# Last-layer weight residues on GpSimd, the first expert's ReLUs on ScalarE, and other orders of the work around the first steps, the hand-over and the last layer

## Chip, cores and metric

One Trainium2 chip, and one of its cores. The metric is the device time of one execution in microseconds (us); lower is better. The number given for a kernel is the median of several runs on one chip.

## What is computed

Three layers follow one another; all data are float32.

```python
# attention: B=4, 8 heads, S=576, head_dim 64; local mask (window 32) or strided mask (stride 32)
x = attention(q, k, v)                      # reshaped to (2304, 512)
# first layer: 8 experts, d_ff 1024
P = exp(x @ w_gate - max)                   # (2304, 8)
for _ in range(8):
    P /= P.sum(1, keepdims=True) + 1e-09
    P /= P.sum(0, keepdims=True) + 1e-09
    P *= N / E
for e in range(8):
    out += P[:, e:e+1] * (np.maximum(x @ w1[e], 0.0) @ w2[e])
# last layer: d_ff 1536
xn = x / sqrt(mean(x*x) + 1e-06) * rms_g
g = xn @ w_gate; val = xn @ w_val
out = (g * sigmoid(g) * val) @ w_out
```

## The kernel before, in words

**Arithmetic.** Every float32 operand of the large products is split into a high part (rounded by ScalarE, a `Copy` into a float32r tile) and a low part (operand minus high part, one subtraction). A product of two operands is then three matmuls: high x high, high x low, low x high (L1776 to L1778). On top of that a two by two Strassen-Winograd scheme is used: seven block products (`O_A11`, `O_A12`, `O_S2`, `O_S3`, `O_S1`, `O_S4`, `O_A22`, in this order on TensorE) take the place of eight. The sums of blocks that it needs (T1 to T4 of the activations, S1 to S4 of the weights) are made by GpSimd.

**Steps.** The first layer is 96 steps (`MOE`). A round of six steps (`ROUND`) handles two units of 256 hidden columns for all 2304 tokens, three pairs of 384-token tiles, two steps for each; the place of a step is its number modulo 6. Sixteen rounds ("halves") make eight experts, so the first expert is steps 0 to 11. In each step TensorE interleaves the seven up products of this step with seven down products (`down`) of the two steps before: 84 matmuls. The last layer is steps 96 to 131, twelve for each pair of tiles, each with seven products and some output matmuls (`outputs`).

**Within a step.** After certain products ScalarE copies the PSUM bank `z_bank` out (`snap`, L1085), VectorE adds another bank to the copy (`add`, L1399), and then applies the ReLU, in the first expert alone (`scale`, L1406, in place) and later with the expert's weights (L1409). `keep_c12` (L1425, L1428) does the same for the block that comes straight from PSUM; TensorE's next step may not write `z_bank` before it. GpSimd makes T1 and T3 of this step at its end and T2 and T4 at the beginning of its next turn (`h_sum`, L874). ScalarE makes the high parts (`high`, L1100) and VectorE the low parts (`low`, L1438), in four groups; the group with B11 (`low(s, 0)`) is the first that TensorE's down products need two products into an even step. VectorE also collects the down products from PSUM (`gather`, L1383 and L1390) and makes the low parts of the next weights (`w1_lows` L1310, `wd_low` L1318).

**Order.** Nothing is scheduled at run time: each of the five engines has its list of instructions, written out by hand, and works it off strictly in order; semaphores (`wait_ge`, `then_inc`) link them. So an instruction that waits holds up all that stands behind it on its engine. SyncE issues every DMA, in one list too.

**Weights of the last layer.** Their two parts are prepared during the first layer, in rounds 3 to 14, at places 3 and 4: 24 times SyncE loads half a unit (`load_half`), GpSimd makes four sums (`half_sum`, L862), ScalarE the high part (`half_high`, L1062), VectorE the low part (`half_low`, L1323, 128 x 896), and SyncE writes both to HBM (`keep_half`, L644). The two of a round share one buffer, so the second load waits until the first is written. In SyncE's list `load_plan`, the next round's first weights (`load_w1_apart`, `load_w1` L580, from place 4) and the activations of the next pair (`load_x` L612 and L614, one block after each product, in odd steps) stand behind that.

**Beginning.** In steps 0 and 1 the last pair of x is still being split: `x_high(2, o)` on ScalarE, `x_low(2, o)` on VectorE (L1297), three at the end of step 0 and four in step 1; the gate logits of the last tiles and the first down products come after. Between steps 3 and 10 VectorE also does the eight Sinkhorn passes over P in many small operations (`sinkhorn_rows`, `sinkhorn_cols`); at step 10 the finished P is written to HBM and read back as broadcast rows (`load_plan`, `load_plan_first`).

**Hand-over.** In steps 94 and 95 the sums of squares of the first pair are formed (`square`, `sum_squares`, `square_sums`, `mean_square`, `root` on GpSimd, `norm` on VectorE), then spread by TensorE (`spread_scales`) and applied (`scale_x`, L1462) while the last 14 down products run (`DN_END`), then summed (`x_sums`, L812) and split (`x_high`, `x_low`). For the second and third pair the same happens inside the last layer at steps `SQUARES[p]` (96 and 108) and after, set by `SUMS` and `SPLITS`.

Of the kernel before, what the change touches and what calls it, by code (L numbers as in the profile page):

```python
# [18 lines left out]
DC = DM // P  # L19
# [93 lines left out]

SPLIT_STEPS = [s for s in range(MOE) if split_at(s) is not None]
# [48 lines left out]
SUMS = {p: {SQUARES[p] + 3: (0, 2), SQUARES[p] + 4: (2, 4)} for p in (1, 2)}  # L163
SPLITS = {p: {SQUARES[p] + 5 + i: (2 * i, min(2 * i + 2, 7)) for i in range(4)} for p in (1, 2)}
# [4 lines left out]
def build(nc, q_loc, k_loc, v_loc, q_str, k_str, v_str, gate_w, stream, rms_g, out):  # L169
# [224 lines left out]
    x_ready = sem("x_ready")  # L394
    w1_summed = sem("w1_summed")
# [123 lines left out]

    def w1_block(u, o):  # L520
# [35 lines left out]
    def _(sp):  # L556
# [60 lines left out]
        def keep_x_hi(n, o):  # L617
            sp.wait_ge(x_ready, NPROD * n + o + 1)
            sp.dma_start(kept_xh[n][:, o, :], flat(x_hi[:, n, o]).bitcast(fp32)).then_inc(x_kept[n], 16)

        def keep_x_lo(n, o):
            sp.wait_ge(x_ready, NPROD * n + o + 1)
# [76 lines left out]
        for s in range(MOE):  # L699
# [16 lines left out]
            else:  # L716
# [9 lines left out]
                for o in range(NPROD):  # L726
# [15 lines left out]
            if s == 10:  # L742
# [39 lines left out]
    def _(pool):  # L782
# [25 lines left out]
        def x_sum(n, k):  # L808
            dst, a, b = ((O_T1, O_B12, O_B11), (O_T2, O_B22, O_T1), (O_T3, O_B22, O_B12), (O_T4, O_B21, O_T2))[k]
            if k in (1, 3):  # L810
                pool.wait_ge(x_summed, 4 * n + k)
# [78 lines left out]
        def sum_squares(p):  # L890
            for k, (a, b) in enumerate(((0, 1), (2, 3), (0, 2))):
# [20 lines left out]
        def x_low(n, o):  # L912
            pool.wait_ge(x_hi_done, NPROD * n + o + 1)
            nc.gpsimd.tensor_tensor(flat(x_lo[:, n, o]), flat(x_raw[:, n, o]),
                                    flat(x_hi[:, n, o]).bitcast(fp32), ALU.subtract).then_inc(x_ready, 1)
# [18 lines left out]
        def moe_step(s):  # L934
# [34 lines left out]
        for k in range(4):  # L969
            x_sums(TP, k)  # L970
        for s in range(MOE, STEPS):
            for p in (1, 2):
                if s == SQUARES[p]:
                    sum_squares(p)
                if s == SQUARES[p] + 1:
                    root(p)
                for k in range(*SUMS[p].get(s, (0, 0))):
                    x_sums(TP + p, k)

    @block.scalar  # L980
    def _(act):
# [23 lines left out]
        def x_high(n, o):  # L1005
            if n == TP:
                if o == O_B11:
                    act.wait_ge(prod_done, NPROD * MOE)
                if o in (O_T1, O_T2, O_T3, O_T4):
                    act.wait_ge(x_summed, 4 * n + {O_T1: 1, O_T2: 2, O_T3: 3, O_T4: 4}[o])  # L1010
                else:
                    act.wait_ge(xt_out, {O_B11: 1, O_B21: 1, O_B22: 2}[o])
            elif o == O_B11:
                act.wait_ge(x_summed, 4 * n + 4)
# [77 lines left out]

        def high(s, n):
# [58 lines left out]
        def moe_step(s):  # L1152
# [4 lines left out]
            if place == 0 and s:  # L1157
                next_unit = 2 * hf + 1
            snap(s, 0)
# [6 lines left out]
            if s == 1:  # L1166
                high(0, 1)
                high(0, 2)
            high(s, 0)
# [4 lines left out]
            if place == 1:  # L1174
                if hf == 0:
                    wd_high(hf, O_A11)
                wd_high(hf, O_S3)
            if place == 2:
                wd_high(hf, O_S1)
            snap(s, 2)  # L1180
            if s == 0:
                for o in range(3):
# [7 lines left out]
            if place == 1:  # L1190
                wd_high(hf, O_A22)
# [4 lines left out]
            if split_at(s) is not None:  # L1196
                half_high(split_at(s))
            if s == 4:
# [7 lines left out]
            if s == SQUARES[0]:  # L1206
                for c in range(4):
                    square(0, c)
# [3 lines left out]
        def last_layer_step(s):  # L1212
            q = s - MOE
            snap(s, 0)
            if q:
# [24 lines left out]
        for o in range(NPROD):  # L1240
# [6 lines left out]
    def _(dve):  # L1247
# [44 lines left out]
        def x_low(n, o):  # L1292
            if o == O_B11 and n != TP or o in (O_T2, O_T1) and n == TP:
                dve.wait_ge(x_summed, 4 * n + 4)
# [25 lines left out]

        def half_low(i):
            dve.wait_ge(half_hi_done, i + 1)
            nc.vector.tensor_tensor(half_lo[:], half_raw[:], half_hi[:].bitcast(fp32), ALU.subtract)\  # L1323
                .then_inc(half_ready, 1)
# [76 lines left out]
        def scale(s, o):  # L1401
# [3 lines left out]
            if expert_of(s) == 0:  # L1405
                ins = nc.vector.tensor_scalar(v, v, 0.0, None, ALU.max)  # L1406
            else:
                dve.wait_ge(plan_loaded[s // 2 % 2], 16 * ((s // 2 - 2 * TP) // 2 + 1))
                ins = nc.vector.scalar_tensor_tensor(v, v, 0.0, plan_at(s, 0 if o != O_B22 else 1), ALU.max, ALU.mult)  # L1409
            ins.then_inc(scaled, 1)  # L1410

        def keep_c12(s):

            dve.wait_ge(prod_done, NPROD * s + O_S4 + 1)
            if h_freed(s, O_T3):
                dve.wait_ge(dn_done, h_freed(s, O_T3))
            if s == 2:
                for o in (O_T1, O_T2, O_T3, O_T4):
                    dve.wait_ge(x2_kept[H_PLACES.index(o)], 16)
            if s == 1:  # L1420
                dve.wait_ge(logits_t_done, 4)
                dve.wait_ge(x_kept[1], 16 * 2 * NPROD)
            dst = hidden(s, O_T3)[2]
            if expert_of(s) == 0:
                ins = nc.vector.tensor_scalar(dst, z_bank, 0.0, None, ALU.max)  # L1425
            else:
                dve.wait_ge(plan_loaded[s // 2 % 2], 16 * ((s // 2 - 2 * TP) // 2 + 1))
                ins = nc.vector.scalar_tensor_tensor(dst, z_bank, 0.0, plan_at(s, 1), ALU.max, ALU.mult)  # L1428
            ins.then_inc(c12_done, 1)
# [25 lines left out]
        def scale_x(p, t):  # L1455
# [3 lines left out]
            for c in range(DC):  # L1459
# [607 lines left out]
```

## Time and profile before

| | |
|---|---|
| median of 3 runs | 2102.67 us (2101.04 to 2103.28) |
| the profiled execution, its own time | 2100.74 us |
| its span, first to last instruction | 2098.9 us |
| mean granted TensorE clock | 0.984 |
| TensorE busy | 2001.5 us (95%) |
| VectorE busy | 1789.0 us (85%) |
| ScalarE busy | 789.0 us (38%) |
| GpSimd busy | 884.2 us (42%) |

In a profile PE is TensorE's matmuls, PEld its weight loads, DVE VectorE, ACT ScalarE, POOL GpSimd, SP SyncE ("SPq": its queue). Times are us from the span's start unless marked ns. A line number is that of the kernel. "<-" after an idle time names what released the engine.

### The profile page before, as it was taken

The numbers are of one execution on the slowest core, as the hardware profiler recorded it, in microseconds if no ns is written. First come the engines' busy times: TensorE is split into PE (matmuls) and PEld (weight loads), VectorE is DVE, ScalarE is ACT, GpSimd is POOL, SyncE is SP. The second block draws the span as 40 slices with busy tenths as digits, with TensorE's granted clock in tenths as the row PEclk, the third lists the DMA queues.
The fourth block names the chain that finished last, engine by engine and source line by source line (L and its number), as shares of the span: only waits on it lengthen the run. The fifth ranks groups of instructions, "written<-read, shape, count | busy, mean of one in ns | idle before, by whom it ended". The sixth has DMA issues, their size and how long they took to land. (4 is left out here: it accounts for less than half of the span.)

```text
span 2098.9 us, 32361 instructions
## 1 busy us (share of the span) xinstructions
PE 2001.5 (95%) x11450; PEld 1913.5 (91%) x11451; DVE 1789.0 (85%) x2389; ACT 789.0 (38%) x1413; POOL 884.2 (42%) x790
## 2 busy tenths in 40 slices
PE   9979898899999999999999999999999799999999
PEld 7879888889999999999999999999999789989998
DVE  6766988899999999899999989999997777777666
ACT  5632333233333334333333433433343334333332
POOL 2772436564545546454554645454464310110000
PEclk9988999999999999999999999999999899999999
DMA  6683636576686768668676866867683345455553
GB/s 214 223 317 139 221 136 242 159 249 211 226 296 222 248 212 283 213 228 289 217 254 212 284 224 217 290 225 244 213 283 108 120 161 183 178 191 186 201 204 112
DMA packets 248671, 453.09 MB, mean 216 GB/s; under 512 B 19536, under 2 KB 129728, under 8 KB 248512
## 3 DMA queue, kind: packets, MB, share of 16 engines
q1 hardware_dynamic: 248512, 451.02, 62.9%
q8 instruction: 93, 1.52, 0.3%
q14 instruction: 66, 0.54, 0.1%
HBM read 407.62 MB, written 43.33 MB: 215 GB/s over the span
## 5 line engine op out<-in xcount | busy, mean ns | idle before, releaser
L874 POOL TENSOR_TENSOR h_raw<-h_raw,h_raw 128x384 f32<-128x384 f32 x384 | 431.2, 1144 | 517.7 <-DVE h_raw L1428 375.2
L1100 ACT ACTIVATE h_split<-h_raw 128x768 fp32r<-128x768 f32 (+1 forms) x384 | 283.6, 763 | 686.7 <-POOL h_raw L874 551.9
L1776 PE MATMUL ps<-h_split,wd_hi 128*128 128x384 f32 x1344 | 460.4, 343 | 55.1 <-DVE h_split L1438 24.0
L1776 PE MATMUL ps<-x_hi,w_hi 128*128 128x384 f32 x1344 | 456.1, 339 | 20.2 <-ACT h_raw L1085 11.4
L1778 PE MATMUL ps<-x_hi,w_lo 128*128 128x384 f32 x1344 | 452.5, 337 | 0.0
L1777 PE MATMUL ps<-x_lo,w_hi 128*128 128x384 f32 x1344 | 452.1, 336 | 0.0
L1777 PE MATMUL ps<-h_split,wd_hi 128*128 128x384 f32 x1344 | 452.1, 336 | 0.0
L1778 PE MATMUL ps<-h_split,wd_lo 128*128 128x384 f32 x1344 | 452.0, 336 | 0.0
L1438 DVE TENSOR_TENSOR h_split<-h_raw,h_split 128x768 fp32r<-128x768 f32 (+1 forms) x384 | 438.6, 1144 | 8.1 <-POOL h_raw L874 8.1
L1390 DVE TENSOR_TENSOR acct<-ps,acct 128x768 f32<-128x768 f32 x324 | 307.5, 949 | 28.1 <-PE ps L1778 28.0
L1776 PEld LDWEIGHTS ps<-h_split,wd_hi 128*128 128x128 f32 x1344 | 254.0, 189 | 81.9 <-issue 44.0
L1776 PEld LDWEIGHTS ps<-x_hi,w_hi 128*128 128x128 f32 x1344 | 254.5, 189 | 27.2 <-ACT h_raw L1085 14.4
L1777 PEld LDWEIGHTS ps<-x_lo,w_hi 128*128 128x128 f32 x1344 | 254.7, 190 | 0.0
L1778 PEld LDWEIGHTS ps<-x_hi,w_lo 128*128 128x128 f32 x1344 | 254.5, 189 | 0.0
L1777 PEld LDWEIGHTS ps<-h_split,wd_hi 128*128 128x128 f32 x1344 | 254.4, 189 | 0.0
L1778 PEld LDWEIGHTS ps<-h_split,wd_lo 128*128 128x128 f32 x1344 | 254.2, 189 | 0.0
L1409 DVE SCALAR_TENSOR_TENSOR h_raw<-h_raw,plan_b 128x384 f32<-128x384 f32 x252 | 195.7, 777 | 17.4 <-DMA plan_b<-kept_plan 8.8
L1085 ACT ACTIVATE h_raw<-ps 128x384 f32<-128x384 f32 x288 | 139.5, 484 | 173.2 <-PE ps L1778 171.7
L1399 DVE TENSOR_TENSOR h_raw<-ps,h_raw 128x384 f32<-128x384 f32 x288 | 158.2, 549 | 24.2 <-ACT h_raw L1085 14.9
L1399 DVE TENSOR_TENSOR gv<-ps,gv 128x384 f32<-128x384 f32 x108 | 60.0, 556 | 76.0 <-ACT gv L1090 63.4
L862 POOL TENSOR_TENSOR half_raw<-half_raw 128x128 f32<-128x128 f32 x96 | 58.9, 623 | 120.2 <-DMA half_raw<-stream 116.5
L1090 ACT ACTIVATE gv<-ps 128x384 f32<-128x384 f32 x108 | 53.0, 490 | 128.1 <-PE ps L1778 128.0
(171 smaller groups left out, 2967.9 us busy)
## 6 DMA issues: line engine op xcount, KB each, us to landing
x_hi<-kept_xh SPq DMA_DIRECT2D x329, 384.0 KB, 4.6
x_lo<-kept_xl SPq DMA_DIRECT2D x329, 384.0 KB, 5.6
plan_b<-kept_plan SPq DMA_DIRECT2D x45, 384.0 KB, 8.5
wb_hi<-kept_hi SPq DMA_DIRECT2D x18, 896.0 KB, 4.5
wb_lo<-kept_lo SPq DMA_DIRECT2D x18, 896.0 KB, 6.4
wa_hi<-kept_hi SPq DMA_DIRECT2D x17, 896.0 KB, 4.5
wa_lo<-kept_lo SPq DMA_DIRECT2D x17, 896.0 KB, 6.4
kept_hi<-half_hi SPq DMA_DIRECT2D x24, 448.0 KB, 3.8
```

Of the source, the lines that this page charges most:

```text
L862: nc.gpsimd.tensor_tensor(half_raw[:, dst, :], half_raw[:, a, :], half_raw[:, b, :], op)\
L874: nc.gpsimd.tensor_tensor(hidden(s, o)[2], hidden(s, a)[2], hidden(s, b)[2], ALU.subtract)\
L1085: nc.scalar.activation(hidden(s, o)[2], z_bank, ACT.Copy).then_inc(snapped, 1)
L1090: nc.scalar.activation(gv[:, q % 2, (GATE0, VAL0, VAL1)[k], :], z_sw[q % 2], ACT.Copy)\
L1100: nc.scalar.activation(hi, src, ACT.Copy).then_inc(h_hi_done[n], 1)
L1390: ins = nc.vector.tensor_tensor(v, src, v, ALU.add)
L1399: nc.vector.tensor_tensor(dst, src, dst, ALU.add).then_inc(added, 1)
L1409: ins = nc.vector.scalar_tensor_tensor(v, v, 0.0, plan_at(s, 0 if o != O_B22 else 1), ALU.max, ALU.mult)
L1438: nc.vector.tensor_tensor(lo, src, hi.bitcast(fp32), ALU.subtract).then_inc(h_ready[n], 1)
L1776: nc.tensor.matmul(out_ap, a_hi, b_hi, start=first, stop=False, **free)
L1777: nc.tensor.matmul(out_ap, a_hi, b_lo, start=False, stop=False, **free)
L1778: return nc.tensor.matmul(out_ap, a_lo, b_hi, start=False, stop=last, **free)
```

## The change

Six edits, told by where they lie.

1. **Halves of the last layer's weights (24 times):** the low part is made by GpSimd, for the even ones (place 3) before T1 and T3 of the step, for the odd ones (place 4) after them. The high part of the even ones moves ahead of `snap(s, 2)` on ScalarE. SyncE writes the even ones to HBM after its sixth `load_x` of the step and not behind the seventh.
2. **First expert (steps 0 to 11):** the three ReLUs and the one from PSUM go from VectorE to ScalarE, the last one behind the weight splits of its step.
3. **Steps 0 and 1:** `x_low(2, o)` for the last four blocks goes to GpSimd (own semaphore `x2_ready`), the first three move behind step 1's first add; `low(0, n)` is spread over step 1; one weight split moves later.
4. **Steps 10 and 11:** the loads of P's rows are issued behind the fourth `load_x` of step 11.
5. **Hand-over:** squares and their sums in two portions, `root` behind the sums T1 and T3, `norm(0)` behind the end of step 95 on VectorE, the spreading two products later, T3 of x on VectorE, the last three blocks of x split in step 96.
6. **Second and third pair, in the last layer:** `scale_x` in halves over three steps, one sum of x in each of four steps, each behind a product, and the splits two steps later.

```diff
+PLAIN = 2 * ROUND
+X2_APART = NPROD - 3
-SUMS = {p: {SQUARES[p] + 3: (0, 2), SQUARES[p] + 4: (2, 4)} for p in (1, 2)}
-SPLITS = {p: {SQUARES[p] + 5 + i: (2 * i, min(2 * i + 2, 7)) for i in range(4)} for p in (1, 2)}
+SUMS = {p: {SQUARES[p] + 3 + i: i for i in range(4)} for p in (1, 2)}
+SPLITS = {p: {SQUARES[p] + 7 + i: (2 * i, min(2 * i + 2, 7)) for i in range(4)} for p in (1, 2)}
...
+                    if s == 11 and o == 3:
+                        sp.wait_ge(plan_kept, 32)
+                        load_plan(2 * TP)
+                        load_plan_first(0)
+                    if o == O_S4 and split_at(s) is not None:
+                        keep_half(split_at(s))
...
-                sp.wait_ge(plan_kept, 32)
-                load_plan(2 * TP)
-                load_plan_first(0)
-            if split_at(s) is not None:
+            if split_at(s) is not None and s % 2 == 0:
                 keep_half(split_at(s))
...
+        def half_low(i):
+            pool.wait_ge(half_hi_done, i + 1)
+            nc.gpsimd.tensor_tensor(half_lo[:], half_raw[:], half_hi[:].bitcast(fp32), ALU.subtract)\
+                .then_inc(half_ready, 1)
...
+            if s == 1:
+                for o in range(3, NPROD):
+                    x_low(2, o)
...
             scale_first(s)
+            if split_at(s) is not None and split_at(s) % 2 == 0:
+                half_low(split_at(s))
             if s == SQUARES[0]:
-                sum_squares(0)
+                sum_squares(0, 0, 1)
+            if s == SQUARES[0] + 1:
+                sum_squares(0, 1, 3)
+            h_sum(s, O_T1)
+            h_sum(s, O_T3)
             if s == SQUARES[0] + 1:
                 root(0)
-            h_sum(s, O_T1)
-            h_sum(s, O_T3)
+            if split_at(s) is not None and split_at(s) % 2:
+                half_low(split_at(s))
...
-        for k in range(4):
+        for k in (0, 1, 3):
             x_sums(TP, k)
...
-                for k in range(*SUMS[p].get(s, (0, 0))):
-                    x_sums(TP + p, k)
+                if s in SUMS[p]:
+                    pool.wait_ge(prod_done, NPROD * s + 3)
+                    x_sums(TP + p, SUMS[p][s])
...
+        def relu(s, o):
+            v = hidden(s, o)[2]
+            act.wait_ge(added, 3 * s + SCALE_COUNT[o])
+            nc.scalar.activation(v, v, ACT.Relu).then_inc(scaled, 1)
+        def relu_c12(s):
+            act.wait_ge(prod_done, NPROD * s + O_S4 + 1)
...
+            nc.scalar.activation(hidden(s, O_T3)[2], z_bank, ACT.Relu).then_inc(c12_done, 1)
...
+            if 1 <= s <= PLAIN:
+                relu(s - 1, O_B21)
             snap(s, 0)
...
+            if s < PLAIN:
+                relu(s, O_B11)
             high(s, 0)
...
+            if split_at(s) is not None and split_at(s) % 2 == 0:
+                half_high(split_at(s))
             snap(s, 2)
+            if s < PLAIN:
+                relu(s, O_B22)
...
+            if split_at(s) is not None and split_at(s) % 2:
                 half_high(split_at(s))
+            if 0 < s < PLAIN:
+                relu_c12(s)
...
             gather(d - 1, O_A12)
+            norm(0)
             low(s, 1)
             gather(d, O_A11)
             low(s, 2)
             gather(d, O_S3)
             low(s, 3)
+            scale_x(0, 0)
             gather(d, O_S2)
-            scale_x(0, 0)
+            scale_x(0, 1)
             gather(d, O_A22)
-            scale_x(0, 1)
-            gather(d, O_S1)
             x_low(TP, O_B11)
             x_low(TP, O_B21)
+            gather(d, O_S1)
+            sum_t3()
             gather(d, O_S4)
             gather(d, O_A12)
-            for o in range(2, NPROD):
-                x_low(TP, o)
+            x_low(TP, O_T2)
+            x_low(TP, O_T3)
```

## Rows read from the trace of the kernel before

**Rows 1.** Windows: stretch, length, busy us of five engines, clock, DMA share, GB/s.
```profile
110.21:177.41 67.20, 55.85 (x273) 53.65 (x272) 40.08 (x52) 20.81 (x39) 34.30 (x24) 0.80 0.66 240
177.41:311.87 134.46, 124.61 (x695) 121.70 (x694) 119.95 (x202) 42.56 (x74) 49.78 (x46) 0.97 0.53 186
311.87:365.32 53.45, 48.03 (x255) 46.94 (x254) 45.61 (x52) 18.79 (x32) 32.90 (x27) 0.92 0.66 230
...
1611.80:1681.20 69.40, 55.41 (x289) 52.23 (x289) 49.82 (x69) 22.80 (x36) 28.26 (x18) 0.90 0.27 95
1681.20:1722.40 41.20, 37.91 (x195) 34.61 (x194) 31.80 (x59) 12.07 (x25) 8.12 (x4) 0.96 0.42 154
```

**Rows 2.** Windows of single steps, 70 to 73.
```profile
1230.26:1244.82 14.56, 14.56 (x85) 14.56 (x85) 13.11 (x17) 5.05 (x8) 4.67 (x7) 1.00 0.59 183
1244.82:1260.25 15.43, 14.85 (x86) 14.53 (x86) 13.22 (x16) 6.22 (x11) 8.09 (x9) 1.00 0.89 309
1260.25:1276.39 16.14, 14.84 (x86) 14.52 (x85) 16.04 (x20) 6.71 (x12) 9.30 (x9) 1.00 0.69 249
1276.39:1292.30 15.91, 14.98 (x85) 14.45 (x85) 15.77 (x20) 5.76 (x10) 9.71 (x9) 1.00 0.79 285
```

**Rows 3.** Windows: the sum over the twelve stretches place 5 with place 0.
```profile
sum 376.99, PE 358.16 PEld 348.19 DVE 353.32 ACT 160.22 POOL 214.68; mean PE 29.85 PEld 29.02 DVE 29.44 ACT 13.35 POOL 17.89
```

**Rows 4.** Groups by form: busy us, mean ns, idle before and releaser.
```profile
L1323 DVE TENSOR_TENSOR half_lo<-half_raw,half_hi 128x896 fp32r<-128x896 f32 x23 | 43.7, 1898 | 0.0
```
**Rows 5.** Groups by form, GpSimd: subtraction of 768 columns into a low part.
```profile
L914 POOL TENSOR_TENSOR x_lo<-x_raw,x_hi 128x768 fp32r<-128x768 f32 x14 | 25.1, 1820 | 0.2
```
**Rows 6.** Groups by form, VectorE to 330 us, and ScalarE: the ReLUs and what resembles them.
```profile
L1406 DVE TENSOR_SCALAR h_raw<-h_raw 128x384 f32<-128x384 f32 x36 | 21.6, 600 | 1.1
L1425 DVE TENSOR_SCALAR h_raw<-ps 128x384 f32<-128x384 f32 x12 | 6.6, 553 | 4.5 <-PE ps L1778 4.5
...
L1100 ACT ACTIVATE h_split<-h_raw 128x384 fp32r<-128x384 f32 x96 | 50.5, 526 | 134.7 <-DVE h_raw L1409 127.5 <-DVE h_raw L1406 7.2
```
**Rows 7.** Timeline of steps 69 to 71, VectorE: start, length, instruction, idle before.
```profile
1248.39 1.77 DVE L1438 TENSOR_TENSOR h_split<-h_raw,h_split 128x768 fp32r<-128x768 f32 x1
...
1255.96 0.69 DVE L1310 TENSOR_TENSOR w_lo<-w_raw,w_hi 128x512 fp32r<-128x512 f32 x1 [2.15 <-POOL w_raw L833]
```
**Rows 8.** Timeline of the same steps, GpSimd.
```profile
1242.00 1.97 POOL L862 TENSOR_TENSOR half_raw<-half_raw 128x128 f32<-128x128 f32 x4 [9.24 <-DMA half_raw<-stream]
1243.91 5.43 POOL L874 TENSOR_TENSOR h_raw<-h_raw,h_raw 128x384 f32<-128x384 f32 x4
1252.21 3.66 POOL L833 TENSOR_TENSOR w_raw<-w_raw 128x256 f32<-128x256 f32 x4 [2.87 <-DMA w_raw<-stream]
```
**Rows 9.** Timeline of the same steps, SyncE's queue.
```profile
1238.66 1.25 SPq L638 DMA_DIRECT2D half_raw<-stream  x2
```
**Rows 10.** Waits of TensorE, 110.2 to 177.4 us: total, times, longest.
```profile
PE ps L1776 <- ACT h_raw L1085: 7.3, 3, 5.2
PE ps L1776 <- DVE h_split L1438: 2.4, 1, 2.4
```
**Rows 11.** Waits of TensorE, 311.9 to 365.3 us.
```profile
PE ps L1776 <- DMA x_lo<-kept_xl: 3.6, 2, 3.0
```
**Rows 12.** Waits of TensorE, 1611.8 to 1681.2 us.
```profile
PE ps L1776 <- ACT gv L1090: 5.8, 3, 3.8
PE ps L1776 <- DVE h_split L1438: 4.1, 1, 4.1
PE ps L1776 <- ACT h_raw L1085: 2.0, 1, 2.0
PE ps L1776 <- DVE acct L1390: 1.7, 1, 1.7
```
**Rows 13.** Waits of TensorE, 1681.2 to 1722.4 us.
```profile
PE ps L1776 <- DVE sh_lo L1624: 3.3, 2, 3.0
```
**Rows 14.** Timeline, GpSimd, in the second pair's preparation.
```profile
1702.55 8.28 POOL L812 TENSOR_TENSOR x_raw<-x_raw 128x768 f32<-128x768 f32 x4 [21.73 <-DVE x_raw L1462]
```

More of the change, by code:

```diff
@@ L888, in scale_first, with sum_squares @@
                 ins.then_inc(acc_scaled, 1)
-        def sum_squares(p):
-            for k, (a, b) in enumerate(((0, 1), (2, 3), (0, 2))):
+        def sum_squares(p, first, end):
+            for k in range(first, end):
+                a, b = ((0, 1), (2, 3), (0, 2))[k]
                 pool.wait_ge(sq_done, 4 * p + (2, 4, 4)[k])
@@ L1190, in moe_step @@
             if place == 1:
+                if hf == 0:
+                    wd_high(hf, O_S3)
                 wd_high(hf, O_A22)
@@ L1206, in moe_step @@
             if s == SQUARES[0]:
-                for c in range(4):
-                    square(0, c)
+                square(0, 2)
+                square(0, 3)
             if s:
@@ L1214, in last_layer_step @@
             snap(s, 0)
+            if q == 0:
+                for o in range(4, NPROD):
+                    x_high(TP, o)
             if q:
@@ L1239, in _ @@
         high(MOE - 1, 3)
-        for o in range(NPROD):
+        for o in range(4):
             x_high(TP, o)
@@ L1453, in norm, with scale_x @@
             last.then_inc(diag_ready, 1)
-        def scale_x(p, t):
+        def scale_x(p, t, chunks=range(DC)):
             dve.wait_ge(scale_done, 2 * p + t + 1)
             src = scale_bank(p, t)
-            for c in range(DC):
+            for c in chunks:
                 o = ((O_B11, O_B12), (O_B21, O_B22))[c // 2][t]
@@ L1512, in small_work @@
                     sinkhorn_rows()
-            if s == SQUARES[0] + 1 and k == 1:
+            if s == SQUARES[0] + 1 and k == 3:
                 mean_square(0)
-            if s == SQUARES[0] + 1 and k == 3:
-                norm(0)
         def weights(s, k):
@@ L1537, in weights @@
                     wd_low(hf, o)
-            if k == 3 and split_at(s) is not None:
-                half_low(split_at(s))
         def moe_step(s):
@@ L1547, in moe_step @@
             add(s, 0)
-            scale(s, O_B11)
+            if s >= PLAIN:
+                scale(s, O_B11)
+            if s == 1:
+                for o in range(3):
+                    x_low(2, o)
             if d >= 0 and not even:
@@ L1560, in moe_step @@
             if s == 1:
-                for o in range(3, NPROD):
-                    x_low(2, o)
+                low(0, 0)
+                low(0, 1)
             small_work(s, 1)
@@ L1574, in moe_step @@
             add(s, 2)
-            scale(s, O_B21)
-            if s == 1:
-                for n in (1, 2, 3):
-                    low(0, n)
-            if s == 0:
-                for o in range(3):
-                    x_low(2, o)
-            low(s, 0)
+            if s >= PLAIN:
+                scale(s, O_B21)
+            if s:
+                low(s, 0)
             weights(s, 3)
@@ L1635, in last_layer_step @@
             add(s, 0)
+            if q == 0:
+                for o in range(4, NPROD):
+                    x_low(TP, o)
             if q:
@@ L1658, in more_x @@
                 if s == SQUARES[p] + 2 and k == 1:
-                    scale_x(p, 0)
+                    scale_x(p, 0, range(0, 2))
                 if s == SQUARES[p] + 3 and k == 0:
-                    scale_x(p, 1)
+                    scale_x(p, 0, range(2, DC))
+                if s == SQUARES[p] + 3 and k == 1:
+                    scale_x(p, 1, range(0, 2))
+                if s == SQUARES[p] + 4 and k == 0:
+                    scale_x(p, 1, range(2, DC))
                 first, end = SPLITS[p].get(s, (0, 0))
@@ L1925, in between @@
                     spread_scales(p, 0)
[L1926 removed]
+                if s == SQUARES[p] + 3 and k == 3:
                     spread_scales(p, 1)
```

120 lines of the change are left out of this document (74 added, 46 removed).

## Prediction, made before the changed kernel was run

> **What bounds the kernel now.** TensorE is busy 95% of the span and VectorE 85%, so the first question is where TensorE stands still and who let it go again. I read the windows of whole stretches first. An undisturbed step of the first layer is step 70: 14.56 us, all of it matmuls, at the full clock (1.00, which is 2.4 GHz) [rows 2]. Against 14.56 us for each step, the eight steps from 177.4 to 311.9 us took 134.46 instead of 116.5, and 53.45 us went on the three steps after them instead of 43.7. The first three steps took 67.20 us at a mean clock of 0.80, so 13.4 us of them (a fifth) were lost to the lower level of 1.2 GHz alone [rows 1]. Then single steps of the middle: 71, 72 and 73 took 15.43, 16.14 and 15.91 us, with VectorE busy for 16.04 of 16.14 and 15.77 of 15.91: it is the bound there, while in step 70 it has 1.45 us to spare [rows 2]. Places 5 and 0 cost too much in each of the twelve rounds that prepare last-layer weights: 376.99 us for 24 steps, where 24 x 14.56 = 349.4, so 27.6 us, 2.3 a round [rows 3]. Last the waits at both ends of the last layer's preparation [rows 12, 13].
>
> **The sum is made against the profiled execution** (2100.74 us, of which the span is 2098.9). The median shown is 1.9 us above it, and I add that at the end.
>
> **1. Weight halves to GpSimd.** VectorE loses 24 subtractions of 1.898 us [rows 4], 45.6 us of work. That is no gain by itself: at places 3 and 4 it has slack, as step 70 shows. What counts is the chain behind it. In step 69 VectorE's half_low ended late, SyncE then wrote the half, waited for the landing and issued the second load only at 1238.66, and behind it stood the row load and the next round's weights [rows 9]. GpSimd waited 9.24 us for the half and, after four sums of 5.43 us, 2.87 us for the new weights; its four sums of these took 3.66 us until 1255.87, and VectorE, idle for 2.15 us, could only then go on [rows 7, 8]. From there to the end of step 73 it is saturated, and step 71 (0.9 over), and the wait of step 72 (1.6 over) on `low(s, 0)`, are the bill. In the new order the first half is ready before the step's last products: its high part follows the sums at place 3, and GpSimd is idle there. What it pays is 1.82 x 896 / 768 = 2.12 us at least (from x_lo, [rows 5]); a sum beside VectorE's work took up to 8.28 / 4 = 2.07 for 768 columns, so 2.4 at most [rows 14]. The second load is then issued some 4 us sooner and the new weights are in before GpSimd asks. At place 4 GpSimd does T1 and T3, the half (2.1 to 2.4), T2 and T4 (5.43 / 4 = 1.36 each [rows 8]), then the sums for the next weights. Its late sums of the half (1242.00 to 1243.91) no longer hold up T1, which I put at 1242.5; T2 then ends at 1242.5 + 3 x 1.36 + 2.2 = 1248.8 and T4 at 1250.1, where it ended at 1249.3. The 2.87 us wait goes, and the sums are ready at 1253.8, 2.1 us sooner. VectorE needs T2 for `low(s, 1)`, so it starts that no sooner than at 1248.39 as before [rows 7]: its own saved 1.9 us are lost again in that wait. Only the 2.15 us of idle time come back. They cover step 71's 0.9 whole and most of step 72's 1.6; no more than VectorE's lag can go, as its last add waits for TensorE. Step 73 stays as it is. Against it: two 2.1 us instructions of GpSimd a round beside VectorE, whose low part of 768 columns took 1.77 us beside GpSimd's sums [rows 7] where GpSimd itself needs 1.82 [rows 5]; at place 3 that hits it with little over 1 us of slack, if that step is like step 70. I take 0.9 of 2.3 us a round as kept by that and by what I do not see, so 12 x 1.4 = 17 us gained. Ends: 27 gained, and 12 lost (1 us a round, below).
>
> The Trainium skill's page "SBUF — State Buffer", section "Who interferes with whom", states that a VectorE instruction with two SBUF inputs and a GpSimd instruction that reads SBUF exclude each other, the second blocked until the first is through. The 1.77 us of [rows 7] fit it. By that rule alone each moved half could stop VectorE for as long as it runs, and the move would bring VectorE nothing; this is the second rival below, whose price is worked out from rows there.
>
> **2. ReLUs of the first expert.** VectorE loses 36 x 0.600 and 12 x 0.553 = 28.2 us over 12 steps, 2.35 a step (issued back to back some 1.9, as neighbours overlap) [rows 6]. ScalarE gets 48 of about 0.5 to 0.53 (its nearest form, [rows 6]), 2.1 a step on top of 42.56 / 8 = 5.3 of 14.56 [rows 1]: it has room. New waits: `snap(s, 0)` now stands behind the ReLU of the last add, which comes about when the new step starts; TensorE asks for the copy three products later (3.1 us), so it is covered by 2 us. The PSUM ReLU stands behind the weight splits, and TensorE's next step waits for it; no row gives what time is left between them, and once it is gone each us of lateness is one of TensorE (this is the lower end here). In steps 3 to 10 there are 18.0 us over the floor, 4 of them clock (134.46 x 0.03) [rows 1], in seven waits of 0.4 to 2.4 us, all on VectorE. With 1.9 us less of work a step between two waits, those under 1.9 go and the others shrink: 8 gained. Ends: 13 gained, 5 lost.
>
> **3. Steps 0 to 2.** The longest wait, 5.2 of 7.3 us, is on ScalarE's copy `snap(1, 2)`, which stood behind the first high part of step 1, behind VectorE's ReLU and add, behind three x_low [rows 10]. These go behind the add: I work out about 2 us less. The wait of 2.4 on `low` [rows 10] goes, as three of the four lows are made earlier. GpSimd gets four x_low of 1.82 = 7.3 us [rows 5] ahead of the weight sums of place 1, and so the ReLU from PSUM of step 1, queued behind `wd_high(S2)` that needs the third of them, comes about when TensorE ends the step: the next in line. With part of the 13.4 us of clock: 7 gained. Ends: 15 gained, 5 lost.
>
> **4. Row loads in step 11.** TensorE waited 3.6 us for x_lo at the start of step 12 [rows 11] and then ran at a lower clock: 53.45 x 0.08 = 4.3 us in that stretch [rows 1]. The first four blocks now go ahead. But VectorE's first ReLU with rows in step 12 needs them, some 5 us later than before, and may wait 2 to 3 us with all behind it. 4 gained; ends: 7 gained, 1 lost.
>
> **5. Hand-over.** 69.40 us at 0.90, so 6.9 us of clock [rows 1], and waits of 5.8, 4.1, 2.0 and 1.7 [rows 12]. The 2.0 (GpSimd's three sums of squares ahead of T2) goes, as one alone stands there. The 4.1 (`norm` ahead of the last add and `low(95, 0)`) shrinks to about 1, but `norm` now stands ahead of `low(95, 1)`, which TensorE needs two products later: 2 come back there. The 1.7 (a `gather` behind `scale_x`) becomes worse: the gather of S1 now stands behind two x_low, and I expect 3 to 4. The 5.8 in step 96 shrink, since T3 and three splits leave the chain. 5 gained; ends: 12 gained, 4 lost.
>
> **6. Preparation inside the last layer.** In step 100 TensorE waits 3.0 us [rows 13] and the clock costs 41.20 x 0.04 = 1.6 [rows 1]; the window of the third pair is alike. Cause: VectorE's h_low at 1709 runs beside the 8.28 us block of x sums [rows 14]. In the new order two sums at most stand together, and at another place. 2 x (3.0 + 1.6) = 9.2, of which 8. Ends: 10 gained, 0.
>
> Sum: 17 + 8 + 7 + 4 + 5 + 8 = 49. 2100.7 - 49 + 1.9 = **2054 us**.
>
> **Rivals.**
> *The steady rounds keep their stalls.* VectorE is saturated at places 0 and 1 (16.04 and 15.77 us of work against 14.56 [rows 2]); what goes in step 72 then comes back in step 73, or blocking by the half at place 3 makes a new stall at place 4. For: the busy times. Against: part of them is slowing by GpSimd and waits that are caught up. Part 1 then gives 5 instead of 17: 2066.
> *Slower: GpSimd becomes the bound at place 4.* The half stands between T3 and T2. If the second load lands as late as before (sums at 1242.00 [rows 8]), T2 and T4 end 2.1 to 2.4 us later, with them ScalarE's high part, the copy behind it, and VectorE's `low(s, 1)`; and the halves stop VectorE for 2.1 to 2.4 us twice a round, where it paid 1.9. It decides once T4 ends over 1.5 us later than now. Per round then 2.4 + 2.4 - 0.5 = 4.3, 52 us in twelve, against 32 from the other parts: 2123. Against it: the load is issued sooner by the same edit.
> *ReLUs cost ScalarE more than the row of its copies.* If each needed another function table than the copies, TensorE would wait for ScalarE in steps 0 to 11. No ReLU of ScalarE is in the trace. Taking parts 2 and 3 as the 10 us lost that their ends give: 2079.
> The Trainium skill ("ScalarE: Activation LUTs", section "Rules for kernel authors") advises VectorE for a ReLU; here a ReLU takes either 0.6 or about 0.53 us [rows 6], and the idle engine is ScalarE.
>
> **Chances.** Forecast (within 2036 to 2060) 0.53; first rival (2060 to 2080) 0.25; ReLUs 0.05; better than 2036 0.07; nothing or slower 0.10, of it the second rival 0.06. The range of 8 in 10 leaves 0.07 below and 0.12 above: 2034 to 2088. About 0.2% (4 us) is what a measurement of this kernel can tell from no change. Faster by more 0.89, within 0.04, slower 0.07.
>
> **What would show it.** Part 1: the sum of [rows 3] falls to about 360; GpSimd no longer waits for new weights, nor VectorE's L1310 for GpSimd; step 73 unchanged. If the idle time before L1310 is gone and the stalls remain, saturation was the cause. Part 2: no waits on VectorE over 1.5 us in steps 3 to 10. Part 3: the 5.2 us wait below 3.5. Part 4: no wait for x_lo at step 12, perhaps one of VectorE for plan_b. Part 5: the 4.1 split in two, a gather wait of 3 to 4. Part 6: no wait on sh_lo over 1 us, clock 1.00 there. Wrong: GpSimd's half over 3 us, or ScalarE as the releaser of TensorE in steps 0 to 11.

## The result, and where the time went

The changed kernel takes **2076.2 us** (median of three runs, 2073.9 to 2080.9) against 2102.67 before: ratio 0.988, 95% interval [0.9851, 0.9908], 26.5 us less. Forecast were 2054, in a range of 2034 to 2088. The direction holds and the time lies in the range, but only half of the 49 us came. The profiled execution has a span of 2079.2 us, 19.8 below that of before (2098.9); the stretches below are read from this pair, and the 7 us between the two differences are scatter of single executions (the profiled one is the slowest of the three). One execution of experiment 4 took 3909 us, without a cause that the record shows, and is left out of its median.

Windows of the kernel after, for the stretches of [rows 1] in their order (steps 0 to 2, 3 to 10, 11 to 13, 95 to 97, 98 to 100): stretch, length, busy us of TensorE, its weight loads, VectorE, ScalarE and GpSimd, clock, DMA share, GB/s.
```profile
110.44:170.37 59.93, 52.31 (x273) 50.14 (x272) 35.05 (x37) 26.02 (x50) 42.75 (x28) 0.86 0.72 269
170.37:297.25 126.88, 123.13 (x696) 121.63 (x696) 103.16 (x170) 57.69 (x106) 54.32 (x46) 0.97 0.56 197
297.25:348.52 51.27, 46.25 (x254) 45.06 (x253) 45.79 (x49) 20.93 (x38) 35.14 (x28) 0.97 0.70 240
1605.94:1670.94 65.00, 53.84 (x290) 51.20 (x289) 52.76 (x70) 23.07 (x36) 25.52 (x16) 0.92 0.29 102
1670.94:1707.16 36.22, 35.98 (x193) 33.32 (x193) 28.62 (x59) 11.74 (x24) 3.71 (x2) 1.00 0.46 168
```
Each of these stretches became shorter: by 7.3, 7.6, 2.2, 4.4 and 5.0 us. So the missing time is between them, most of it in the rounds that prepare the last layer's weights. Windows of steps 69 to 73 after (70 to 73 are those of [rows 2]), and then the sum over the twelve stretches of places 5 and 0, which answers to [rows 3]:
```profile
1209.19:1225.89 16.70, 14.80 (x85) 14.51 (x85) 15.33 (x18) 5.48 (x9) 9.78 (x11) 1.00 0.79 269
1225.89:1240.45 14.56, 14.56 (x85) 14.56 (x85) 11.38 (x16) 5.27 (x9) 6.46 (x9) 1.00 0.75 224
1240.45:1255.17 14.72, 14.72 (x85) 14.54 (x85) 14.62 (x17) 6.01 (x10) 10.16 (x9) 1.00 0.90 296
1255.17:1270.07 14.90, 14.84 (x85) 14.52 (x85) 14.83 (x18) 6.71 (x12) 8.06 (x8) 1.00 0.69 248
1270.07:1286.00 15.93, 15.01 (x85) 14.46 (x85) 15.79 (x20) 5.76 (x10) 9.74 (x9) 1.00 0.80 285
...
sum 355.51, PE 354.81 PEld 348.77 DVE 353.46 ACT 152.58 POOL 218.78; mean PE 29.57 PEld 29.06 DVE 29.46 ACT 12.71 POOL 18.23
```
Steps 71 and 72 took 15.43 and 16.14 us before and take 14.72 and 14.90; step 73 is unchanged. Over twelve rounds places 5 and 0 gained 376.99 - 355.51 = 21.5 us, more than the 17 forecast. But step 69, place 3, takes 16.70 us. The sums over the twelve steps at place 3, first of the kernel before, then after:
```profile
sum 177.51, PE 177.25 PEld 174.19 DVE 161.01 ACT 65.59 POOL 91.95; mean PE 14.77 PEld 14.52 DVE 13.42 ACT 5.47 POOL 7.66
```
```profile
470.18:488.50 18.32, 16.42 (x86) 16.12 (x85) 15.33 (x18) 5.51 (x9) 9.81 (x11) 0.91 0.69 248
563.50:580.19 16.69, 14.81 (x85) 14.52 (x85) 15.31 (x18) 5.48 (x9) 9.77 (x10) 1.00 0.78 272
...
sum 205.20, PE 182.53 PEld 179.04 DVE 183.85 ACT 65.58 POOL 117.02; mean PE 15.21 PEld 14.92 DVE 15.32 ACT 5.46 POOL 9.75
```
Nine of the twelve steps grew by about 1.9 us; in three the clock fell after the standstill as well (0.91), and they grew by 3.2 to 3.6. Together 27.7 us were lost there. VectorE is busy for 15.3 us instead of 13.4 in each of them with the same 18 instructions: something made them longer. The timeline of steps 69 to 71 after, VectorE, then TensorE's first matmul of the awaited product, then GpSimd (start, length, instruction), and last VectorE's pair in step 69 of the kernel before:
```profile
1216.27 3.20 DVE L1403 TENSOR_TENSOR wd_lo<-wd_raw,wd_hi 128x512 fp32r<-128x512 f32 x2
1219.39 0.94 DVE L1470 TENSOR_TENSOR acct<-ps,acct 128x768 f32<-128x768 f32 x1
...
1240.20 2.52 DVE L1488 SCALAR_TENSOR_TENSOR h_raw<-h_raw,plan_b 128x384 f32<-128x384 f32 x1
```
```profile
1219.57 0.41 PE L1860 MATMUL ps<-h_split,wd_hi 128*128 128x384 f32 x1 [1.90 <-issue]
```
```profile
1216.83 2.09 POOL L944 TENSOR_TENSOR half_lo<-half_raw,half_hi 128x896 fp32r<-128x896 f32 x1 [1.89 <-ACT half_hi L1104]
...
1238.22 1.99 POOL L897 TENSOR_TENSOR h_raw<-h_raw,h_raw 128x384 f32<-128x384 f32 x2 [1.75 <-DVE h_raw L1496]
1240.17 2.13 POOL L944 TENSOR_TENSOR half_lo<-half_raw,half_hi 128x896 fp32r<-128x896 f32 x1
1242.26 2.61 POOL L897 TENSOR_TENSOR h_raw<-h_raw,h_raw 128x384 f32<-128x384 f32 x2
1244.83 4.62 POOL L856 TENSOR_TENSOR w_raw<-w_raw 128x256 f32<-128x256 f32 x4
```
```profile
1222.53 1.28 DVE L1318 TENSOR_TENSOR wd_lo<-wd_raw,wd_hi 128x512 fp32r<-128x512 f32 x2
```
VectorE's two `wd_lo`, of which the second is A12's, took 3.20 us, and 1.28 before. They ran while GpSimd made its low part of the half, and TensorE stood still until 1219.57. The kernel before had no time to spare here either: its pair ended at 1223.81 and TensorE began the product at 1223.91, and that distance is 0.1 us in all twelve rounds, before and after. Its waits in the rounds after, 505 to 1546 us (total, times, longest):
```profile
PE ps L1860 <- issue: 20.8, 11, 1.9
PE ps L1860 <- DVE acct L1470: 10.2, 11, 1.0
```
The 11 waits of 1.9 us are the down product of A12 at place 3. The profile names no releaser for them, only "issue", but they end when the pair does. The odd half at place 4 (1240.17) stops VectorE just as well, for 2.52 instead of 0.56 us, and costs nothing that the trace shows: place 4 takes 14.56 us and step 71 14.72. The rest of [rows 8] went as worked out: the sums of the next weights stand without a wait for their load (1244.83), where GpSimd waited 2.87 us. The second load is issued at 1230.73, 4.8 us into step 70, where it came 8.4 us into it before (1238.66 [rows 9], the step's start 1230.26 [rows 2]).

### The profile page after: what moved, and what is told of

The parts are those of the page before. It is cut to its first block and busy times, and to the rows that moved or that the text cites. A ratio compares the mean times of both kernels' runs of the same rounds, so it can differ in the third digit from the quotient of the medians.

```text
span 2079.2 us, 32369 instructions
## 1 busy us (share of the span) xinstructions
PE 1996.7 (96%) x11450; PEld 1914.4 (92%) x11451; DVE 1768.1 (85%) x2314; ACT 811.1 (39%) x1461; POOL 946.4 (46%) x817
## 5 line engine op out<-in xcount | busy, mean ns | idle before, releaser
L897 POOL TENSOR_TENSOR h_raw<-h_raw,h_raw 128x384 f32<-128x384 f32 x384 | 425.7, 1129 | 505.2 <-DVE h_raw L1496 393.6
L1506 DVE TENSOR_TENSOR h_split<-h_raw,h_split 128x768 fp32r<-128x768 f32 (+1 forms) x384 | 444.0, 1160 | 3.4 <-ACT h_split L1161 2.9
L1488 DVE SCALAR_TENSOR_TENSOR h_raw<-h_raw,plan_b 128x384 f32<-128x384 f32 x252 | 214.8, 852 | 20.2 <-DMA plan_b<-kept_plan 11.6
L1479 DVE TENSOR_TENSOR gv<-ps,gv 128x384 f32<-128x384 f32 x108 | 60.1, 557 | 75.0 <-ACT gv L1132 61.5
L1403 DVE TENSOR_TENSOR wd_lo<-wd_raw,wd_hi 128x512 fp32r<-128x512 f32 x80 | 93.2, 1181 | 0.0
```

Source lines behind the costliest of these rows:

```text
L897: nc.gpsimd.tensor_tensor(hidden(s, o)[2], hidden(s, a)[2], hidden(s, b)[2], ALU.subtract)\
L1403: nc.vector.tensor_tensor(wd_lo[:, :, o, :], src, wd_hi[:, :, o, :].bitcast(fp32), ALU.subtract)\
L1479: nc.vector.tensor_tensor(dst, src, dst, ALU.add).then_inc(added, 1)
L1506: nc.vector.tensor_tensor(lo, src, hi.bitcast(fp32), ALU.subtract).then_inc(h_ready[n], 1)
```

## Experiments

**1. The half waits for A12.** GpSimd's even half starts once VectorE has made the low part that TensorE asks for.
```diff
             if split_at(s) is not None and split_at(s) % 2 == 0:
+                pool.wait_ge(wd_ready, NPROD * (hf + 1))
                 half_low(split_at(s))
```


> The changed kernel, but GpSimd's low part of the even half (place 3) waits until VectorE's wd_low(A12) is through. Theory (the two low parts exclude each other, and the one of A12 is what TensorE waits for at place 3): step 69 falls from 16.7 to about 14.8 us and the twelve steps at place 3 together by 8 x 1.9 + 4 x 3.3 = 28 us; the half is kept about 1 us later, which places 5 and 0 hardly feel. 2048 to 2052 us. Rival (place 3 is late because of ScalarE's earlier half_high ahead of its copy, or of GpSimd's load as such): no change, 2072 to 2080 us. Third: the later half delays T1 and T3 and the keep, the 28 us come half: about 2062.

Measured: 2051.5 us, ratio 0.9756 [0.9741, 0.9772], 24.7 us under the changed kernel. VectorE and GpSimd in the same step, and the sum of place 3:
```profile
1193.37 1.28 DVE L1404 TENSOR_TENSOR wd_lo<-wd_raw,wd_hi 128x512 fp32r<-128x512 f32 x2
1194.58 0.95 DVE L1471 TENSOR_TENSOR acct<-ps,acct 128x768 f32<-128x768 f32 x1
1195.44 2.23 DVE L1507 TENSOR_TENSOR h_split<-h_raw,h_split 128x768 fp32r<-128x768 f32 x1
...
1194.74 2.12 POOL L944 TENSOR_TENSOR half_lo<-half_raw,half_hi 128x896 fp32r<-128x896 f32 x1 [2.70 <-DVE wd_lo L1404]
```
```profile
sum 177.42, PE 177.42 PEld 174.32 DVE 175.06 ACT 63.14 POOL 111.49; mean PE 14.79 PEld 14.53 DVE 14.59 ACT 5.26 POOL 9.29
```
The pair takes 1.28 us again and place 3 is where it was before the change. The half still stops VectorE, but now it hits the low part of `h_split` (2.23 instead of 0.95 us), and TensorE does not wait for that in this step. Beside the same GpSimd instruction the gather, which reads PSUM and SBUF, keeps its 0.95 us. Places 5 and 0 gave back 2.3 us (357.8 against 355.5).

**2. Zeros instead of the low part.** GpSimd writes zeros in place of the even halves' low parts, so this kernel leaves out half of the low parts of the last layer's weights.
```diff
+            if i % 2 == 0:
+                for n in range(7):
+                    ins = nc.gpsimd.memset(half_lo[:, n, :].bitcast(fp32), 0.0)
+                ins.then_inc(half_ready, 1)
+                return
```


> The changed kernel, but the even half's low part is not computed: in its place GpSimd writes zeros to the same tile in seven memsets, which read nothing from SBUF (the low parts of half of the last layer's weights are left out). Same waits, same order. Theory of exclusion by reading: the stall at place 3 goes, VectorE's subtraction of A12 takes its 0.6 us again, about 2048 us. If any work of GpSimd on SBUF at that time stops VectorE, or if ScalarE's order is the cause, place 3 stays at 16.7 us: 2072 to 2080.

Measured: 2050.1 us, 0.9754 [0.9738, 0.977]; place 3 sums to 177.7 us. VectorE, GpSimd:
```profile
1196.08 1.28 DVE L1408 TENSOR_TENSOR wd_lo<-wd_raw,wd_hi 128x512 fp32r<-128x512 f32 x2
...
1196.62 1.08 POOL L946 MEMSET half_lo<- 128x128 f32 x7 [1.88 <-ACT half_hi L1109]
```
All semaphore waits and ScalarE's order are those of the changed kernel, and the memsets lie on top of the second subtraction, yet it is not slowed. So neither ScalarE's new order nor the mere presence of GpSimd is the cause. The memsets are shorter than the subtraction (1.08 us against 2.1), so this run compares a write of half the length, not an equal one; with experiment 1, where the full subtraction stops a low part of VectorE and not the gather from PSUM, it points to both engines reading SBUF.

**3. Part 1 undone**: both halves on VectorE, their high parts behind the third copy and SyncE's keep at the end of the step, as before.
```diff
-            if split_at(s) is not None and split_at(s) % 2 == 0:
-                half_low(split_at(s))
...
+            if k == 3 and split_at(s) is not None:
+                half_low(split_at(s))
...
```


> The changed kernel with both halves' low parts back on VectorE, ScalarE's high parts and SyncE's keep where they were before. Theory: places 5 and 0 lose the 21 us again, place 3 gives its 28 us back, so part 1 as made is worth nothing or a loss: 2069 to 2077 us. Rival (my forecast: part 1 brings 17 us): 2093 us.

Measured: 2070.3 us, 0.9848 [0.9834, 0.9862]. Places 5 and 0 sum to 377.4 us again and place 3 to 177.4. Part 1 as made costs 5.9 us. The intervals of these two medians overlap, but the profiles give the same: 27.8 us lost at place 3, 21.9 gained at places 5 and 0. With experiment 1's wait part 1 brings 2070.3 - 2051.5 = 18.8. The forecast of 17 was for the second of these two.

**4. ReLUs back on VectorE.**
```diff
-            if s < PLAIN:
-                relu(s, O_B11)
...
+            if s < PLAIN:
+                ins = nc.vector.tensor_scalar(v, v, 0.0, None, ALU.max)
```


> The changed kernel with all 48 ReLUs of the first expert back on VectorE at their old places; the new order of steps 0 to 2 stays. My forecast of part 2 (8 us): 2084 us, the difference inside steps 3 to 11, in waits for VectorE of up to 2 us. If the 10.9 us that steps 3 to 11 gained are all of it: 2087. Rival (VectorE's slack in steps 0 to 11 hides them): under 2079.

Measured: 2086.0 us, 0.9919 [0.9904, 0.9934]: part 2 is worth 9.8 us. The profile puts 1.9 of them in steps 0 to 2 (61.80 us against 59.92) and 7.1 in steps 3 to 11, where TensorE waits for gathers (4.2 us the longest) and lows again.

**5. The plan's rows back in step 10** (part 4 undone).
```diff
-                    if s == 11 and o == 3:
-                        sp.wait_ge(plan_kept, 32)
-                        load_plan(2 * TP)
-                        load_plan_first(0)
...
+                sp.wait_ge(plan_kept, 32)
+                load_plan(2 * TP)
+                load_plan_first(0)
```


> The changed kernel with the loads of the plan's rows back in step 10, ahead of all row loads of step 11 (part 4 undone). The traces give step 11 3.2 us less after the change and steps 12 to 20 together 5.5 us more. If the 5.5 us come from the later rows: about 2074 us, step 14 without VectorE's wait for plan_b. If they come from GpSimd's scaling beside VectorE's low parts, steps 12 to 20 stay as they are and step 11 costs 3 us again: 2079. My forecast (part 4 brings 4 us): 2080.

Measured: 2079.6 us, 0.9904 [0.9888, 0.992]. In its profile steps 8 to 11 take 63.8 us instead of 60.1 (step 11 alone 17.7 instead of 14.6), and steps 12 to 20 take 154.1 instead of 158.4. The second difference can't be told from scatter: in the profiles of experiments 2, 3, 4, 6 and 7, which have the same instructions there, these steps took 153.8 to 156.4 us. The medians give 3.4 us, and the intervals overlap. Part 4 gains about 3 us in step 11; how much of it the steps behind give back was not settled.

**6. x low parts of step 1 back on VectorE** (one edit of part 3): the loop goes from GpSimd's step to VectorE's.
```diff
             if s == 1:
+                for o in range(3, NPROD):
+                    x_low(2, o)
                 low(0, 0)
                 low(0, 1)
...
```


> The changed kernel with the four low parts of x that step 1 gave to GpSimd back on VectorE, ahead of the lows of step 0 (one edit of part 3 undone). They are 4 x 0.95 us or more of VectorE's work in step 1. Theory (they stood ahead of the second add of step 1, for which TensorE waits): steps 0 to 2 go from 59.9 to 62 or 63 us, 2078 to 2080 us in all. Rival (beside VectorE's own work GpSimd's four of 1.8 us stop it as long as they spare it): no difference in steps 0 to 2, 2076 us.

Measured: 2073.7 us, 0.9869 [0.9845, 0.9893], not apart from the changed kernel in its interval. Steps 0 to 2 take 58.9 us instead of 59.9, and 58.9 to 60.9 in the profiles of the other kernels that leave these steps as the change made them, so this is no difference. TensorE's 1.6 us wait for VectorE's `h_raw` in step 1 is gone, and another of 1.6 us stands ahead of the gate logits. The theory fell. Moving these four to GpSimd gained nothing that can be measured; what part 3 gained lies in its other moves, which were not tested one by one.

**7. Part 6 undone** (sums, splits and scalings of x for pairs 2 and 3).
```diff
-SUMS = {p: {SQUARES[p] + 3 + i: i for i in range(4)} for p in (1, 2)}
+SUMS = {p: {SQUARES[p] + 3: (0, 2), SQUARES[p] + 4: (2, 4)} for p in (1, 2)}
...
```


> The changed kernel with the sums, splits and scalings of x for the second and third pair where they were before the change (part 6 undone). The traces give steps 100 and 112 4.9 us less each after the change: 2086 us, with TensorE waiting for sh_lo again in both. My forecast was 8 us: 2084.

Measured: 2087.3 us, 0.9928 [0.9907, 0.9949]. Steps 100 and 112 of this kernel, and then TensorE's waits in steps 98 to 100:
```profile
1690.16:1707.71 17.55, 14.48 (x61) 13.05 (x61) 10.77 (x15) 4.41 (x9) 4.77 (x3) 0.81 0.37 133
1836.94:1854.45 17.51, 14.46 (x61) 13.05 (x61) 10.75 (x15) 4.41 (x9) 4.75 (x3) 0.81 0.39 134
```
```profile
PE ps L1855 <- DVE sh_lo L1700: 3.3, 2, 3.1
```
The changed kernel takes 11.46 and 11.47 us for these, at clock 1.00. The medians give part 6 11.1 us; in the profiles it is 6.1 a step here and was 4.9 a step in the kernel before, because the clock fell further in this run (0.81 in step 100, 0.90 in that of the kernel before).

**8. Hand-over, two instructions moved** (on the kernel of experiment 1).
```diff
-            norm(0)
             low(s, 1)
+            norm(0)
...
+            gather(d, O_S1)
             x_low(TP, O_B11)
             x_low(TP, O_B21)
-            gather(d, O_S1)
```


> The kernel e1_half_waits (2051.5 us) with the gather of S1 ahead of the two x_low, and norm behind low(95, 1). Theory: TensorE's waits of 3.9 us for that gather and of 2.4 us for h_split in step 95 go, since VectorE's two x_low (4.42 us beside GpSimd's 4.88 us of x sums) no longer stand ahead of the gather: step 95 falls from 41.7 to about 36, 2045 us. Rival: the x_low behind it are then late for step 96, whose wait grows by the same: 2050 us.

Measured: 2047.3 us, 0.9747 [0.9732, 0.9763]. Step 95 falls from 41.7 to 35.6 us and steps 96 and 97 grow from 21.3 to 24.1, with a wait of 3.0 us for `x_lo`. So each theory has its share: 6.1 gained, 2.7 given back. The 4.2 us between the medians are not clear of noise by themselves, as the intervals of experiments 1 and 8 overlap; the 3.4 of the profile agree with them.

**9. The plan's rows asked for two blocks sooner** in steps 13, 15 and 17 (on experiment 1).
```diff
+                    if s in (4 * TP + 1, 4 * TP + 3, 4 * TP + 5) and o == 4:
+                        load_plan((s + 1) // 2)
...
-                if s in (4 * TP + 1, 4 * TP + 3, 4 * TP + 5):
-                    load_plan((s + 1) // 2)
```


> The kernel e1_half_waits with the plan's rows for steps 14, 16 and 18 asked for after the fifth block of steps 13, 15 and 17, ahead of the last two row loads. Theory: VectorE's waits for plan_b in steps 14 to 18 (2.5 us in step 14) shrink and steps 14 to 18 lose 3 to 5 us: 2047 us. Rival: VectorE then runs beside GpSimd's scaling sooner and is stopped by it instead: 2051 us.

Measured: 2044.2 us, 0.9732 [0.9716, 0.9748]. Step 14 takes 15.3 us instead of 19.6, step 15 19.6 instead of 18.6, and steps 16 to 20 77.9 instead of 81.0. VectorE waited for `plan_b` three times in steps 13 to 20 of experiment 1, 9.3 us in all, and does not wait for it here.

**10. Sinkhorn behind the gather in step 7** (on experiment 1).
```diff
+            if s != 7:
                 small_work(s, 0)
             weights(s, 0)
             if d >= 0:
                 gather(d, O_A11 if even else O_S1)
+            if s == 7:
+                small_work(s, 0)
```


> The kernel e1_half_waits with the first Sinkhorn part of step 7 behind the gather of S1, not ahead of it. Theory: TensorE's 3.2 us wait for that gather in step 7 goes, with 1.7 us of clock: step 7 falls from 20.0 to about 16, 2047 us. Rival: the sums of the Sinkhorn columns come later, and TensorE or VectorE waits for them in the same step: 2051 us.

Measured: 2052.7 us, 0.977 [0.9755, 0.9785]: no gain. Step 7 falls from 20.0 to 17.3 us, step 8 grows from 15.3 to 16.9, and the waits are new ones (`wd_lo` 1.9, `col_part` 1.4, the sums of the columns). The rival holds for the total; of its two reasons the wait for the sums is there, and `wd_lo` was not named.

**11. Scaling of 8 of 768 columns of the accumulators** (on experiment 1); the kernel leaves out the rest of it.
```diff
-                v = flat(acct[:, p, c])
-                ins = nc.gpsimd.tensor_tensor(v, v, plan_b[:, (p + 1) % 2, :], ALU.mult)
+                v = flat(acct[:, p, c])[:, 0:8]
+                ins = nc.gpsimd.tensor_tensor(v, v, plan_b[:, (p + 1) % 2, 0:8], ALU.mult)
```


> The kernel e1_half_waits, but GpSimd's scalings of the accumulators in steps 12 to 17 cover 8 of 768 columns (the rest of the accumulators is left unscaled, so this part of the computation is left out). Steps 13 to 20 take 138.4 us there, 21.8 more than eight undisturbed steps. Theory (VectorE's low parts of 512 and 768 columns are stopped by these 4.1 to 4.8 us pairs of GpSimd): step 14's wait for wd_lo and step 15's go, 8 to 12 us gained, about 2042. Rival (the rows of the plan and VectorE's own load set these steps): 2049 to 2052.

Measured: 2040.3 us, 0.9711 [0.9689, 0.9733]: 11.2 us, as much as the profiles of steps 13 to 20 show (127.3 against 138.4). One place of it, step 13 of the changed kernel, VectorE and then GpSimd:
```profile
339.43 2.33 DVE L1403 TENSOR_TENSOR wd_lo<-wd_raw,wd_hi 128x512 fp32r<-128x512 f32 x1
341.68 2.56 DVE L1506 TENSOR_TENSOR h_split<-h_raw,h_split 128x768 fp32r<-128x768 f32 x1
```
```profile
338.91 4.51 POOL L909 TENSOR_TENSOR acct<-acct,plan_b 128x768 f32<-128x768 f32 x2
```
In experiment 11 the same low part of `h_split` takes 0.95 us. The run takes two things away at once, the stopping and GpSimd's time, so it doesn't say how the 11 us split between them.

**12. Experiments 1, 8 and 9 together.**


> The kernel e1_half_waits with the edits of e7_handover and e8_plan_mid both. They touch stretches 1100 us apart (steps 13 to 18, and 95 to 97), so their gains should add: 2051.5 - 4.2 - 7.2 = 2040 us (2037 to 2043). If one of the two gains was only scatter between executions: 2044 to 2047.

Measured: **2039.5 us**, 0.9706 [0.9686, 0.9727]. The gains add. All four executions (2037.7 to 2040.1 us) lie below all of experiment 8 (2045.9 to 2049.7) and of experiment 9 (2042.7 to 2046.0). The kernel is 63 us under before and 37 under the changed one.

## Why the forecast was half right

**Part 1, the step that failed.** Its mechanism behind the half was right: the load sooner, the sums without a wait, stalls of steps 71 and 72 gone, step 73 unchanged, 21.5 us where 17 were worked out. The term that failed is the sentence "I take 0.9 of 2.3 us a round as kept by that and by what I do not see". What the half does at place 3 costs 27.7 / 12 = 2.3 us a round, not at most 0.9. I had priced the half as load on VectorE that competes with "little over 1 us of slack" in the step. But slack of a step doesn't help an instruction that TensorE awaits in its middle: `wd_lo` of A12 was on time with nothing to spare, as the trace of the kernel before had shown (0.1 us from its end to the product), so its delay of 1.9 us became 1.9 us of TensorE. So -17 became +5.9 (experiment 3): 22.9 us, which is the whole distance of 22 between 2054 and 2076; the errors of the other parts cancel.

The first rival had named this ("blocking by the half at place 3 makes a new stall"), with 2066 us and a chance of 0.25. It placed the stall at place 4, and let part 1 still gain 5. The stall stands at place 3, and it is larger than what the other places bring. The prediction tied the rule that it quoted against the change to its second rival alone, with a chance of 0.06. The Trainium skill's rule ("SBUF — State Buffer", section "Who interferes with whom") is borne out in each of its parts by rows here. Two SBUF inputs on VectorE beside a reading GpSimd: 3.20 instead of 1.28 us. An input from PSUM: 0.95 us as ever. GpSimd only writing: 1.28 us.

**The slower rival** (GpSimd the bound at place 4) did not come: place 4 stays at 14.56 us. Its condition failed, as the second load came 3.6 us sooner in the step. Its other term, the halves that stop VectorE for about their own length, did come (1.9 us at place 3, 2.0 at place 4), and only the first cost time.

**Part 2:** -8 forecast, -9.8 measured (experiment 4). ScalarE's ReLUs take 518 ns (36) and 483 ns (the 12 from PSUM), about the 0.5 to 0.53 worked out. One of the signs of being wrong was ScalarE as the releaser of TensorE in steps 0 to 11: it still is that in steps 0 to 2 (4.9 us in three waits, 7.3 before) and in no step from 3 to 11. One wait on VectorE of over 1.5 us was left in steps 3 to 10, where none was foretold: 3.2 us for the gather of step 7, behind the Sinkhorn work. The page "ScalarE: Activation LUTs", section "Table sets: the hidden batching unit", of the Trainium skill says that relu is in every set; no further table load appears here (two of 1283 ns, as before), so the third rival had no ground.

**Part 3:** -7 forecast, -7.3 in the stretch, of which 1.9 belong to the ReLUs (experiment 4's profile; these steps scatter by 2 us between profiles). The long wait fell from 5.2 to 2.7 us (TensorE's waits after, steps 0 to 2):
```profile
PE ps L1860 <- ACT h_raw L1127: 4.9, 3, 2.7
PE ps L1860 <- DVE h_raw L1479: 1.6, 1, 1.6
```
The part of the reason that gave GpSimd's x low parts a use was wrong (experiment 6).

**Part 4:** -4 forecast, 3.2 us gained in step 11 and an unknown part of it given back behind (experiment 5). `x_lo` still holds TensorE for 1.4 us at step 12, not 0. The wait of VectorE for `plan_b` is there, 3.72 us, but in step 14 and not in step 12, and experiment 9 shows what such waits cost.

**Part 5:** -5 forecast, -4.4. As foretold, the wait on the gather is 3.9 us, and `h_split` keeps two waits (3.1 together, 2.4 the longest) (TensorE's waits, steps 95 to 97):
```profile
PE ps L1860 <- DVE acct L1470: 3.9, 1, 3.9
PE ps L1860 <- ACT gv L1132: 3.8, 3, 1.7
PE ps L1860 <- DVE h_split L1506: 3.1, 2, 2.4
```
The gather waits for two x low parts, and these take 4.42 us while GpSimd sums x beside them for 4.88. That fits the same exclusion; no run isolates it here.

**Part 6:** -8 forecast, -9.5 in the profiles (5.0 in steps 98 to 100, 4.6 in those behind), 11 by experiment 7. The wait on `sh_lo` is 0.2 us and the clock 1.00.

**Also unforeseen:** steps 14 to 20 lost 4.4 us (117.3 to 121.7); in the profiles of experiments 2, 3, 4, 6 and 7, with the same instructions there, they took 118.7 to 121.1, so the loss is 1.4 us at the least. That the late rows and GpSimd's scaling cost time in these steps is shown (experiments 9 and 11), but not that they are what changed.

## What to carry to other kernels

An instruction moved to GpSimd must be priced by what VectorE has issued or is about to issue while it runs, not by busy shares: list VectorE's instructions with two SBUF inputs in that window, and ask for each when TensorE wants its result. If one of them is awaited in less than the moved instruction's length, hold GpSimd behind it with a wait; here that one wait was worth 24.7 us, though it made the moved work later. How little time an awaited instruction has to spare can be read before the change is made, from its end to the start of what waits for it: 0.1 us here. A rule that speaks against a change deserves its own term in the sum at its full price, before an allowance is taken.

## What the runs showed that was not expected

- Two subtractions of 512 columns took 3.20 us beside a GpSimd subtraction of 2.09 us: 1.92 over their own 1.28, nearly the whole length of the other. GpSimd's was not lengthened by it (2.09 us here, 2.12 in experiment 1, where it ran at another time), so at this place VectorE paid all.
- A standstill of 1.9 us at place 3 was followed by a lower clock in three of twelve rounds and by none in nine, for steps that are otherwise alike: 18.3 against 16.7 us. Four other profiles with the same standstill (experiments 4, 5, 6 and 7) show the lower clock in two or three of the twelve, and which rounds it is differs from profile to profile.
- The memsets of 7 x 128 columns took 1.08 us and slowed no VectorE instruction that they overlapped: at place 3 VectorE is busy for 13.4 us a step in experiment 2, as in the kernel before.
